# Gated linear attention with its state stepped by 64 tokens in place of 128, ahead of two MLPs

**Profiler page.** How to read it: one execution, slowest core, us unless ns; L and a number is a source line. 1 busy time by engine, 2 the same in 40 slices (tenths; PEclk the granted TensorE clock), 3 DMA queues, 4 the chain that set the end, 5 groups by cost and what they waited for, 6 DMA issues and landing times.

```text
span 874.2 us, 15035 instructions
## 1 busy us (share of the span) xinstructions
PE 867.8 (99%) x6072; PEld 728.8 (83%) x6072; DVE 398.9 (46%) x726; ACT 286.3 (33%) x579; POOL 6.2 (1%) x20
## 2 busy tenths in 40 slices
PE   9999999999999999999999999999999999999998
PEld 7899988888888888878888888888888888888886
DVE  7887764455554445421343454333333343343232
ACT  3733332223223222323433433322322332332322
POOL 2000000000000000000000000000000000000000
PEclk9999999999999999999999999999999999999999
DMA  7966553334334331322411200200200200000000
GB/s 229 308 183 174 154 137 114 79 81 124 93 100 143 88 79 48 87 67 78 145 55 55 91 0 1 73 1 0 73 1 1 72 1 1 37 0 1 37 1 36
DMA packets 79316, 66.57 MB, mean 76 GB/s; under 512 B 46480, under 2 KB 65008, under 8 KB 79248
## 3 DMA queue, kind: packets, MB, share of 16 engines
q1 hardware_dynamic: 79120, 65.42, 25.4%
q0 software_dynamic: 128, 0.20, 0.1%
HBM read 46.20 MB, written 14.68 MB: 70 GB/s over the span
## 4 chain that ended last, share of the span: by engine, by line
PE 97%; DVE 1%; DMA 1%; issue 0%; SPq 0%; ACT 0%; DVEq 0%
PE acc_ps L539 45%; PE up_ps L522 15%; PE up_ps L521 15%; PE up_ps L523 15%; PE bank_a L426 2%; PE bank_t L478 1%; PE up_ps L499 1%; PE bank_t L456 1%; DMA att_in<-alpha 1%; PE up_ps L478 1%; PE up_ps L556 0%; PE bank_b L426 0%; DVE kk L733 0%; PE bank_a L478 0%; PE bank_t L403 0%
## 5 line engine op out<-in xcount | busy, mean ns | idle before, releaser
L539 PE MATMUL acc_ps<-g_hi,wout_hi 128*128 128x512 f32 (+1 forms) x624 | 235.3, 377 | 0.1
L522 PE MATMUL up_ps<-x_lo,win_hi 128*128 128x512 f32 (+1 forms) x624 | 232.7, 373 | 0.7 <-issue 0.7
L521 PE MATMUL up_ps<-x_hi,win_hi 128*128 128x512 f32 (+1 forms) x624 | 232.8, 373 | 0.0
L539 PE MATMUL acc_ps<-g_lo,wout_hi 128*128 128x512 f32 (+1 forms) x624 | 232.7, 373 | 0.0
L539 PE MATMUL acc_ps<-g_hi,wout_lo 128*128 128x512 f32 (+1 forms) x624 | 232.7, 373 | 0.0
L523 PE MATMUL up_ps<-x_hi,win_lo 128*128 128x512 f32 (+1 forms) x624 | 232.5, 373 | 0.0
L808 DVE TENSOR_TENSOR h<-h 128x512 f32<-128x512 f32 x96 | 66.4, 692 | 243.4 <-ACT h L647 243.4
L814 DVE TENSOR_TENSOR g_lo<-h,g_hi 128x512 fp32r<-128x512 f32 (+1 forms) x208 | 133.5, 643 | 92.1 <-ACT g_hi L642 91.2
L640 ACT ACTIVATE h<-up_ps 128x512 f32<-128x512 f32 (+1 forms) x112 | 60.1, 537 | 266.6 <-PE up_ps L523 263.4
L647 ACT ACTIVATE h<-up_ps 128x512 f32<-128x512 f32 x96 | 57.4, 598 | 262.9 <-PE up_ps L523 262.9
L539 PEld LDWEIGHTS acc_ps<-g_hi,wout_hi 128*128 128x128 f32 x624 | 117.4, 188 | 22.0 <-DVE wout_lo L830 0.5
(11 more groups left out here) (101 smaller groups left out, 507.2 us busy)
## 6 DMA issues: line engine op xcount, KB each, us to landing
att_in<-alpha SPq DMA_DIRECT2D x24, 258.5 KB, 3.8
att_in<-k SPq DMA_DIRECT2D x24, 256.0 KB, 4.1
att_in<-q SPq DMA_DIRECT2D x24, 256.0 KB, 4.3
stage<-w_in SPq DMA_DIRECT2D x16, 384.0 KB, 5.5
stage<-w_out SPq DMA_DIRECT2D x16, 384.0 KB, 3.7
turned_dram<-y SPq DMA_DIRECT2D x20, 256.0 KB, 4.3
kk_tok<-turned_dram SPq DMA_DIRECT2D x80, 64.0 KB, 2.6
att_in<-v SPq DMA_DIRECT2D x24, 192.0 KB, 2.9
```

Source lines behind the costliest of these rows:

```text
L521: pe.matmul(bank, win_hi[:, c, w], x_hi[:, c, cols], start=(c == 0), stop=False)
L522: pe.matmul(bank, win_hi[:, c, w], x_lo[:, c, cols], start=False, stop=False)
L539: last = pe.matmul(acc_ps[c][:, wide], a, b, start=(m == 0 and i == 0), stop=(m == MT - 1 and i == 2))
```

**Old kernel.**

| what | value |
|---|---|
| median of 3 runs | 875.54 us (875.51 to 876.81) |
| the profiled execution | 875.88 us, span 874.2 us |
| TensorE (PE) busy | 867.8 us, 99% |
| weight loads (PEld) busy | 728.8 us, 83% |
| VectorE (DVE) busy | 398.9 us, 46% |
| ScalarE (ACT) busy | 286.3 us, 33% |
| DMA queue q1, share of 16 engines | 25.4% |
| chain that ended last | PE 97%, DVE 1%, DMA 1% |
| granted TensorE clock | 1.0 throughout |

**Reference program.**

```python
def _attn_ref(q, k, v, alpha):                       # (4, 8, 768, 48) each, alpha in 0.8 to 1.0
    state = np.zeros((B, H, D, D), dtype=np.float32)
    for t in range(S):
        state = alpha[:, :, t, :, None] * state + np.einsum('bhd,bhe->bhde', k[:, :, t], v[:, :, t])
        y[:, :, t] = np.einsum('bhd,bhde->bhe', q[:, :, t], state)

def _moe_ref(x, w_in, w_out):                        # (3072, 384), (384, 2048), (2048, 384)
    h = x @ w_in
    sp = np.where(h > 20.0, h, np.log1p(np.exp(np.minimum(h, 20.0))))
    return (h * np.tanh(sp)) @ w_out

def _moe2_ref(x, w_in, w_out):
    h = np.maximum(x @ w_in, 0.0)
    return h * h @ w_out

def reference(...):
    x = attn_out.transpose(0, 2, 1, 3).reshape(3072, 384)
    return _moe2_ref(_moe_ref(x, ...), ...)
```

**Patch.** The state is stepped by half chunks of 64 tokens. Scores are made only within a half (64 by 64 for each half and head), so each of the two increments (first half, second half) is a product of its own, made right behind the scores of the same chunk and no longer behind its values. VectorE adds the first increment to the kept state to give a middle state, and the second to that to give the new state. The decayed part reads the kept state for the first half of the queries and the middle state for the second half. In the first chunk of a batch there was no decayed part; now its second half has one. The decayed keys are written over the loaded keys, which frees the scan buffer, so scan, key scaling and turning of a chunk from 7 on come three steps earlier. TURN goes from 4 to 7: chunks 4 to 6 too are turned on TensorE, all with four plain transposes in place of two and four products. The rest is made on TensorE for five slices in place of four. The loads are put in another order, chunk 3 ahead of several weight slices, and the values of chunk 2 come behind the first up products.

From the kernel before, the removed lines of TensorE's functions are not repeated here.

```diff
-SCAN, SCALE, SCORES, VALUES, INPUT = -3, -2, 0, 4, 8
-def chunk_at(it, step):
+SCAN, SCALE, KEYS, SCORES, VALUES, INPUT = -3, -2, -1, 0, 4, 8
+AHEAD = 3
+def chunk_at(it, step, first=EARLY, end=CHUNKS):
     s, rest = divmod(it - step + 6, 4)
-    return s if rest == 0 and EARLY <= s < CHUNKS else None
+    return s if rest == 0 and first <= s < end else None
...
         def _(sp):
+            def load_decays(s):
+                wait(sp, f_scanned, s - 1)
+                sp.dma_start(a_in[:, s % 2, :], alpha[s // CPB, s % CPB, :, :]).then_inc(a_loaded[s % 2], Q)
+            def load_queries(s):
+                wait(sp, qq_ready, s - 1)
+                sp.dma_start(q_in[:, s % 2, :], q[s // CPB, s % CPB, :, :]).then_inc(q_loaded[s % 2], Q)
+            def load_keys(s):
+                wait(sp, score_done, s - 1)
+                wait(sp, kk_turned, s - 1 - TURN)
+                sp.dma_start(k_in[:, s % 2, :], k[s // CPB, s % CPB, :, :]).then_inc(k_loaded[s % 2], Q)
             def load_chunk(s):
-                slot, batch, chunk = s % 2, s // CPB, s % CPB
-                wait(sp, qq_ready, s - 1)
-                for dst, src, done in ((a_in, alpha, a_loaded), (k_in, k, k_loaded), (q_in, q, q_loaded)):
...
             def att_keys(s):
+                pe.wait_ge(kk_ready, s + 1)
+                wait(pe, kktok_ready, s)
+                if s > EARLY:
+                    pe.wait_ge(y_ready[0], s - 1)
+                for p in range(PAIRS):
+                    last = pe.transpose(turned_keys[:, p, :], pairs(keys_of(s))[:, p, :], ident[:, :])
+                last.then_inc(kkT_done, 1)
+            def att_scores(s):
+                room, keys, queries = room_of(s), pairs(keys_of(s)), pairs(qq[:, s % 2, :])
+                pe.wait_ge(kk_ready, s + 1)
                 pe.wait_ge(qq_ready, s + 1)
+                wait(pe, scorea_ready, before(s))
+                wait(pe, scoreb_ready, before(s))
...
+                    for sub in range(2):
+                        tokens = slice(sub * SUB, (sub + 1) * SUB)
+                        for half in range(2):
+                            rows = slice(half * HP, half * HP + HD)
+                            last = pe.matmul(room.scores[half][tokens, p, :], keys[rows, p, tokens],
+                                             queries[rows, p, tokens], start=True, stop=True)
+                last.then_inc(score_done, 1)
+            def att_inc(s):
                 room, slot = room_of(s), s % 2
                 if s < TURN:
                     pe.wait_ge(kktok_ready, s + 1)
                 else:
                     pe.wait_ge(kk_loaded, (s - TURN + 1) * BLKS * Q)
+                pe.wait_ge(v_loaded[slot], loads(s) * Q)
                 for p in range(PAIRS):
                     for half in range(2):
                         col, row = (2 * p + half) * HD, half * HP
+                        for sub in range(2):
+                            tokens = slice(sub * SUB, (sub + 1) * SUB)
+                            last = pe.matmul(room.inc[sub][row:row + HD, p, :], kk_tok[tokens, p, row:row + HD],
+                                             v_in[tokens, slot, col:col + HD], start=True, stop=True)
...
+            def place(s, p, half, sub):
+                row = p % 2 * HP
+                return room_of(s).y[half][row:row + HD, p // 2, sub * SUB:(sub + 1) * SUB]
+            def att_decayed(s, it=None):
+                queries = pairs(qq[:, s % 2, :])
+                pe.wait_ge(qq_ready, s + 1)
+                if s < EARLY:
+                    for half in range(2):
+                        wait(pe, y_ready[half], s)
+                else:
+                    pe.wait_ge(kktok_ready, min(s + 2, TURN))
+                    pe.wait_ge(y_ready[0], s)
+                    pe.wait_ge(ghi_ready, it)
+                pe.wait_ge(kept_ready, s + 1)
+                pe.wait_ge(mid_ready, s + 1)
+                finds = ((1, mid_state),) if s % CPB == 0 else ((0, kept), (1, mid_state))
+                for p in range(PAIRS):
+                    for sub, of in finds:
+                        for half in range(2):
+                            rows = slice(half * HP, half * HP + HD)
+                            last = pe.matmul(place(s, p, half, sub), of[rows, p, :],
+                                             queries[rows, p, sub * SUB:(sub + 1) * SUB],
+                                             start=(p < 2 and sub == finds[0][0]), stop=False, skip_group_check=True)
+                last.then_inc(decayed_done, 1)
+            def att_values(s, late):
+                slot = s % 2
+                if late:
+                    pe.wait_ge(first_done, s + 1)
+                else:
+                    pe.wait_ge(scorea_ready, s + 1)
+                    pe.wait_ge(scoreb_ready, s + 1)
+                for p in range(PAIRS):
+                    for half in range(2):
+                        sub = 1 - half if late else half
+                        tokens, col = slice(sub * SUB, (sub + 1) * SUB), (2 * p + half) * HD
+                        last = pe.matmul(place(s, p, half, sub), v_in[tokens, slot, col:col + HD],
+                                         score[tokens, half, p, :], start=False, stop=True, skip_group_check=True)
+                        if late and p == PAIRS - 1:
+                            last.then_inc(y_done[half], 1)
+                if not late:
+                    last.then_inc(first_done, 1)
...
-                    pe.wait_ge(state_ready, s + 1)
                 if it == 0:
+                    pe.wait_ge(state_ready, 2)
...
-                att_state(s)
-                att_values(s, 1)
-                if s < EARLY - 1:
-                    rest(2 * s)
+            att_keys(0)
+            att_scores(0)
+            att_inc(0)
+            idle(4)
+            att_decayed(0)
+            att_values(0, 0)
+            att_keys(1)
+            att_values(0, 1)
+            rest(0)
+            att_scores(1)
+            att_inc(1)
+            rest(1)
+            att_decayed(1)
+            att_values(1, 0)
+            att_values(1, 1)
+            rest(2)
+            att_keys(2)
+            rest(3)
+            att_scores(2)
+            att_inc(2)
+            rest(4)
+            idle(2)
             for it in range(LAST):
                 n, m = divmod(it, MT)
                 if m == 0 and n < N1:
                 elif m == 0:
                     pe.wait_ge(x2lo_ready, (n - N1 + 1) * KD)
                 up(it)
+                if it == 0:
+                    att_decayed(2)
+                    att_values(2, 0)
+                if it == 1:
+                    att_values(2, 1)
+                if (s := chunk_at(it, KEYS, end=TURN)) is not None:
+                    att_keys(s)
                 new, s = chunk_at(it, SCORES), chunk_at(it, VALUES)
-                if new is not None and new < TURN:
-                    att_keys(new)
                 if s is not None:
                     att_decayed(s, it)
                 if new is not None:
-                    att_scores(new, 0)
+                    att_scores(new)
                 if s is not None:
                     att_values(s, 0)
                 if new is not None:
-                    att_scores(new, 1)
+                    att_inc(new)
                 if s is not None:
                     att_values(s, 1)
-                    att_state(s, it)
                 if it >= LAG:
...
         @block.vector
...
+            def att_scale_keys(s):
+                dve.wait_ge(k_loaded[s % 2], loads(s) * Q)
+                dve.wait_ge(total_ready, s + 1)
+                dve.tensor_tensor(keys_of(s), keys_of(s), kk[:, :], ALU.mult).then_inc(kk_ready, 1)
+            def att_turn(s):
+                dve.wait_ge(kk_ready, s + 1)
+                dve.transpose(kk[:, :], keys_of(s)).then_inc(kk_turned, 1)
...
             def att_keep(s):
                 wait(dve, state_ready, s)
-                wait(dve, y_done[1], s)
+                wait(dve, decayed_done, s)
                 if s % CPB == 0:
                     dve.memset(kept[:, :, :], 0.0).then_inc(kept_ready, 1)
                     return
                 dve.wait_ge(total_ready, s + 1)
                 dve.tensor_tensor(kept[:, :, :], state[:, :, :],
-                                  total[:, :].rearrange("p (a o) -> p a o", o=1).to_broadcast([P, PAIRS, HD]),
+                                  total[:, s % 2, :].rearrange("p (a o) -> p a o", o=1).to_broadcast([P, PAIRS, HD]),
                                   ALU.mult).then_inc(kept_ready, 1)
             def att_mask(s):
                 room = room_of(s)
-                dve.wait_ge(score_done, s + 1)
-                wait(dve, y_done[1], s)
                 if s == 0:
                     dve.wait_ge(causal_set, 1)
-                keep = causal[:, :].rearrange("p (a t) -> p a t", a=1).to_broadcast([P, GROUPS, SW])
```

(184 more changed lines are left out.)

147 lines of the change are left out of this document (54 added, 93 removed).

**Outcome.** New time over old: 0.9981, so close to no change.

The changed kernel takes 874.29 us (median of 20 runs, 872.62 to 876.9) against 875.84 us (20 runs, 875.02 to 877.31). The ratio is 0.9981, with a 95% interval of 0.9973 to 0.9988: faster by 1.5 us, where about 10 were forecast.

What follows compares the result with a forecast made beforehand. TensorE, 99% busy, was taken as the bound; 12 - 0.9 (middle-state reads) - 2.2 + 0.9 + 1 gave 10 to 11 us, less 1 for the early chain: 866 us, 8 times in 10 between 861 and 873.

Steps and rivals of the forecast that it cites:

- the steady insert: A chunk's attention between an up and a down product in TensorE's queue: 2.47 us, to fall 0.5, 12 for 24 chunks.
- The strongest way to the other side: Short half-row products don't pair over a stretch of 64, each keeping 31 ns; increments add 0.5 us a chunk, near 878.
- the earlier load of chunk 3: With chunk 2's values moved behind the first up product, to give about 1 us in the first 40.
- the early part: The first 40 us: about 1 us gained from moved loads, 1 taken off for the longer chain.
- the longer early chain: Early sequence of keys, ScalarE copy, increment, middle state, values: 1 us taken off the gain.
- the plain transposes: Plain transposes on TensorE give back 0.2 us on each of the first four chunks, 0.9 in all.
- the turned keys: Chunks 4, 5 and 6 turned on TensorE, four transposes at 0.19 us each, cost 2.2 us.

Runs made afterwards that it cites:

- w_out early, 12 products more: Changed kernel with the last two first-w_out slices loaded early, plus 12 output-neutral TensorE products of 8 columns ahead of chunk 0's scores: 874.17 us in one run.

**Why the prediction was wrong.**

The main cause is the new order of the loads. Of the 8.3 us by which the time missed the predicted 866, putting three loads of weights back in their old places took away 5.8: two slices of the first w_out 3.6 us, one slice of w_in 2.2 more.

**Right: the steady insert.** The prediction read 14 ns for a record of 64 columns from the kernel before and summed an insert of 1.98 us where there were 2.47. It measured 1.90. The saving of 0.5 us a chunk was 0.57, and over the chunks after 84 us the kernel gained 10.2 us. The strongest way to the other side, that so many short products can't be issued in pairs, did not come: the records stayed 11 to 15 ns apart over a stretch of 128.

**Wrong, and the largest part: the late w_out loads.** The prediction held that only TensorE's own time counts and not VectorE's or ScalarE's, and of the new order of the loads it priced only the earlier load of chunk 3, together with the values of chunk 2 behind the first up product, at a gain of about 1 us. It did not ask which loads had been put back. The last two slices of the first w_out had been put behind the output moves of chunks 3 and 4 in SyncE's one queue; the last one went out at 68.94 us in place of 43 to 44. ScalarE took its high part at 72.19, VectorE its low part at 72.74, and behind that in VectorE's program stood the scaling of the keys of chunk 6. TensorE waited 3.45 us for these keys. They do not read the slice, but the down products right behind them do, and could not have begun before 73.3 us. The clock fell to half 2.4 us into the wait, and TensorE then worked for 5.76 us at 1.2 GHz. Between the starts of two up products, two steps apart, 6.07 us were lost. With these two loads put back alone the changed kernel took 870.73 us, 3.6 less; with only this late load put into the kernel before, it took 883.68 us, 8.1 more.

**Wrong: the early part.** The prediction took 1 us off for the longer early chain and gave 1 us back, so that apart from the plain transposes it stood at nothing for the first 40 us. In the trace the fourth up product starts 2.35 us late. TensorE stops for 1.76 us in the middle of the increments of chunk 1, with no semaphore to wait for, and the clock is at half from 16.3 to 19.7 us. This too came with the order of the loads: the change had put the third slice of w_in ahead of the values of chunk 2 and the move of chunk 0. With this slice loaded about 5 us later, as before the change, on top of the w_out loads early, the stop fell to 0.66 us, the clock stayed up, and the kernel took 868.50 us, 2.2 us less. Even then the fourth up product starts 0.19 us later than in the kernel before, so no gain of the early part is seen.

**Wrong: the turned keys.** They were priced at 0.74 us of transposes a chunk, and nothing for waiting. The transposes were priced too high: from the first of the four to the next product it is 0.41 us (37.37 to 37.78), where the two and eight records of the kernel before took 0.95 (36.22 to 37.17), so the plain ones give back 0.5 us and not 0.2. But in front of them stand waits for VectorE's key scaling, 3.5 us for the four chunks even with the w_out loads early. From 30 to 50 us VectorE is the near limit. Busy time of TensorE, its weight loads, VectorE, ScalarE and GpSimd in the changed kernel:

```profile
30.00:40.00 10.00, 8.42 (x69) 7.99 (x67) 9.51 (x20) 6.88 (x20) 0.00 (x0) 1.00 0.64 205
40.00:50.00 10.00, 8.98 (x130) 8.62 (x129) 9.88 (x22) 5.90 (x16) 0.00 (x0) 1.00 0.91 301
```

Asking for the keys later does not help: with them in the step of their scores, and the w_out loads early, these waits were gone, but TensorE stopped 6.5 us for ScalarE's copy of the turned keys instead, and the kernel took 874.81 us, 4.1 more. Whether VectorE should turn these chunks is open: with two of them given back to it the kernel took 878.49 us, 4.2 us more than the changed kernel, but there the late w_out slice went out 6.1 us later still.

With the three loads put back the time is 868.50 us, inside the range of 861 to 873 that was given for the change as it stands. The 2.5 us that remain to the predicted 866 are less than the 3.5 us of these waits, which no run took away without putting others in their place, so that they are the cause of the rest is only argued.

**What to carry to other kernels.**

When a change reorders a DMA queue, list for each load when it was issued before and what now stands ahead of it; a load that went back is a new wait for whoever reads it, and in engines that work in order also for whatever stands behind that reader. "TensorE is 99% busy" holds only as long as its suppliers stay ahead: from 30 to 50 us of the changed kernel VectorE is busy for 19.4 of the 20 us and TensorE for 17.4, and there a saving on TensorE can't be summed without VectorE. A wait can cost nearly twice itself where the clock falls with it: here 3.45 us of waiting and, by an estimate from the 5.76 us of work at half clock, 2.9 us more.

**What the runs showed of the hardware.**

**Instruction supply can stop TensorE.** In the changed kernel and in the three variants that have the same first instructions and the same early loads, TensorE stopped after exactly its 449th record, for 1.8 to 2.1 us, with no wait named. (Counted are weight loads, products and the semaphore instructions between them, 439 and 10.) The q8 row of the page is the queue that brings instructions:

```profile
q8 instruction: 54, 0.88, 0.4%
```

54 packets of 16 KB, 48 before the change, stand against 13,956 records of TensorE, 12,413 before: 258 records each. The first packet of the run, by its start time in the trace; how many records TensorE had started then; the DMA share from 12 to 13 us; the stop; and when TensorE goes on:

```
kernel                                first packet  records  share  stop     goes on
before                                12.25 us      260      0.30   none
changed                               13.52 us      380      0.90   1.76 us  15.96 us
w_out loads early                     13.62 us      414      0.97   1.84 us  15.89 us
changed, chunks 5 and 6 by VectorE    13.66 us      388      1.06   1.76 us  16.04 us
w_out early, keys with scores         13.80 us      420      1.03   2.12 us  16.34 us
w_out early, third w_in slice later   12.62 us      323      0.33   0.66 us  14.95 us
w_out early, 12 products more         12.10 us      248      0.59   none
```

In all five kernels that stop, TensorE goes on 2.3 to 2.5 us after the start of the packet. In the two that don't, that moment comes before their 449th record: the kernel before had started only 352 records by 15.3 us, the one with 12 products more 352 by 15.15. Where the packet comes late, with the DMA engines full of bulk loads, the stop is long. That the packet is late because of these loads is shown by the run that moved one of them and left TensorE's instructions alone. Products of half the rows and columns use up instructions faster: the changed kernel had started its 449 records by 14.0 us. The Trainium skill, "Runtime: NRT & Kernel Launch", section "Instruction fetch mechanics", has the instructions fetched in blocks of 16 KiB or 256 instructions; the 258 records per packet agree. It also calls the cost of crossing a block mostly hidden; here stops of up to 2.1 us were not, and the measurement decides.

**Increments of half the rows run faster than expected.** 32 records of 48 columns on 64 rows took 0.36 us, where 16 of 48 columns on 128 rows took 0.50: two start at once, and the pairs are 22 ns apart, in place of 31 ns for each single record.
